# Copies of the next chunk's operand ahead of attention work, and one middle row behind the transpositions

### What does this kernel compute?

```python
for t in range(S):                                   # attention with decay, per head
    cur = np.einsum('bhd,bhe->bhde', u[None] * kt, vt)
    y[:, :, t] = np.einsum('bhd,bhde->bhe', rt, state + cur)
    state = wt[:, :, :, None] * state + np.einsum('bhd,bhe->bhde', kt, vt)
...
X = np.fft.fft(np.fft.fft(x, axis=1), axis=2)        # tokens, then channels
u = x + np.real(X)
un = (u - mu) / np.sqrt(var + 1e-06)
x = u + np.maximum(un @ w_ch1, 0.0) @ w_ch2
...
h = gelu(x @ w_in); uu, v = halves of h              # second MLP
out = x + (uu * (w_sg @ layernorm(v) + b_sg)) @ w_out
```

### What was edited?

ScalarE and VectorE write the high and low parts of the next chunk's operand before the attention unit of the same step, not after it; this concerns steps 11 and 12 of chunk 0 (chunk 2 has no attention units). On TensorE, the middle row of batch 1 is multiplied after the three transpositions that follow the channel transform, not before them; batch 0 keeps its order. All waits and all arithmetic are as before.

```diff
--- before.py
+++ after.py
@@ -827,14 +827,14 @@
                         turn_rows(n // 2)
                     if n % 2 == 0 and f == 5:
                         load_mirrored(n // 2)
+                    if n % 2 == 0 and f >= KF - 1:
+                        for t in range(TT)[:1] if f < KF else range(TT)[1:] if f == KF else ():
+                            high_u(n + 1, t)
                     if n < 2:
                         attend((n, f, 0))
                         attend((n, f, 1))
                     if n == 1 and KF - 2 <= f <= KF:
                         fold_high(1, f - (KF - 2))
-                    if n % 2 == 0 and f >= KF - 1:
-                        for t in range(TT)[:1] if f < KF else range(TT)[1:] if f == KF else ():
-                            high_u(n + 1, t)
 
 
             prepare(0)
@@ -1159,6 +1159,9 @@
                         dve.wait_ge(s_hh, n * KF + (f + 1))
                         dve.scalar_tensor_tensor(HL[:, f % HSLOT, :], hidden_bank(n, f), 0.0,
                                                  HH[:, f % HSLOT, :].bitcast(F32), ALU.max, ALU.subtract).then_inc(s_hl, 1)
+                    if n % 2 == 0 and f >= KF - 1:
+                        for t in range(TT)[:1] if f < KF else range(TT)[1:] if f == KF else ():
+                            low_u(n + 1, t)
                     if n < 2:
                         attend((n, f, 0))
                         attend((n, f, 1))
@@ -1168,9 +1171,6 @@
                         fold_low(1, f - (KF - 1))
                     if n % 2 == 0:
                         rest_of_spectrum(n, f)
-                    if n % 2 == 0 and f >= KF - 1:
-                        for t in range(TT)[:1] if f < KF else range(TT)[1:] if f == KF else ():
-                            low_u(n + 1, t)
                 if n == CHUNKS - 1:
                     for t in range(2):
                         x3_low(0, t)
@@ -1515,13 +1515,19 @@
 
 
 
-                for q in range(KD - 1):
-                    last = channels(PS[0:2, middle_bank[b], 0:DW], slice(HALF, NT), q, KD - 2)
-                last.then_inc(s_fr, 1)
+                def middle_row():
+                    for q in range(KD - 1):
+                        last = channels(PS[0:2, middle_bank[b], 0:DW], slice(HALF, NT), q, KD - 2)
+                    last.then_inc(s_fr, 1)
+
+                if b == 0:
+                    middle_row()
                 for t in range(TT):
                     if b == 0 and t == 2:
                         pe.wait_ge(s_mr, 1)
                     transpose_u(2 * b, t)
+                if b:
+                    middle_row()
                 if b == 0:
                     attend(("channels", 6))
```

### What did one profiled run look like?

One profiled execution on the slowest core, in us unless ns is written; L12 is line 12 of the kernel. 1 busy time (PEld: TensorE's weight loads), 2 busy tenths in 40 slices (PEclk: granted clock), 3 DMA queues, 4 the chain that ended last, 5 costly groups with the idle time before them and its releaser, 6 DMA issues.

```text
span 424.9 us, 10448 instructions
## 1 busy us (share of the span) xinstructions
PE 395.5 (93%) x4324; PEld 374.8 (88%) x4324; DVE 262.6 (62%) x523; ACT 169.5 (40%) x349; POOL 151.0 (36%) x165
## 2 busy tenths in 40 slices
PE   1766879999999999999999999999999999999997
PEld 1755768889898899999989999999899999899996
DVE  4987769899646574456644434124796762796762
ACT  3788455676241665113341121112564220565210
POOL 2999431989602571002000206672026010026000
PEclk9999999999999999999999999999999999999999
DMA  7991237654434000000041484530000002000002
GB/s 248 416 408 58 78 150 239 236 167 135 131 140 141 1 4 2 2 2 2 2 168 57 135 365 104 156 114 2 0 2 1 2 17 95 1 0 2 0 20 93
DMA packets 13080, 41.36 MB, mean 97 GB/s; under 512 B 1512, under 2 KB 5610, under 8 KB 12266
## 3 DMA queue, kind: packets, MB, share of 16 engines
q1 hardware_dynamic: 9648, 24.16, 17.2%
q0 software_dynamic: 1008, 13.01, 7.9%
q10 hardware_dynamic: 2378, 3.54, 2.4%
HBM read 37.16 MB, written 4.72 MB: 99 GB/s over the span
## 4 chain that ended last, share of the span: by engine, by line
PE 85%; POOL 4%; issue 3%; ACT 3%; DVE 2%; DMA 2%; SPq 0%; POOLq 0%; DVEq 0%; ACTq 0%
PE PS L1338 23%; PE PS L1340 22%; PE PS L1339 22%; PE PS L1366 4%; PE PS L1422 3%; POOL R L508 3%; PE PS L1433 2%; DMA R<-r_dram 2%; PE PS L1400 1%; POOL WP L493 1%; PE PS L1539 1%; PE PS L1387 1%; PE PS L1370 1%; PE PS L1490 1%; ACT RM L683 1%
## 5 line engine op out<-in xcount | busy, mean ns | idle before, releaser
L1160 DVE SCALAR_TENSOR_TENSOR HL<-PS,HH 128x384 fp32r<-128x384 f32 x48 | 26.7, 556 | 78.1 <-ACT HH L823 78.1
L823 ACT ACTIVATE HH<-PS 128x384 fp32r<-128x384 f32 x48 | 23.6, 491 | 93.2 <-PE PS L1340 93.2
L1338 PE MATMUL PS<-W2H,HH 128*128 128x384 f32 x144 | 49.7, 345 | 0.0
L1340 PE MATMUL PS<-W2H,HL 128*128 128x384 f32 x144 | 48.2, 335 | 0.0
L1339 PE MATMUL PS<-W2L,HH 128*128 128x384 f32 x144 | 48.2, 334 | 0.0
L1338 PE MATMUL PS<-UTH,W1H 128*128 128x384 f32 x138 | 47.8, 346 | 0.4 <-DVE UTL L1125 0.4
L1340 PE MATMUL PS<-UTH,W1L 128*128 128x384 f32 x138 | 46.2, 335 | 0.0
L1339 PE MATMUL PS<-UTL,W1H 128*128 128x384 f32 x138 | 46.2, 334 | 0.0
L508 POOL TENSOR_TENSOR R<-R,WP 128x384 f32<-128x384 f32 x40 | 40.0, 1003 | 10.0 <-ACT UR L685 5.5
L973 DVE TENSOR_TENSOR KW<-KW,WP 128x384 f32<-128x384 f32 x40 | 32.9, 824 | 8.7 <-PE PS L1366 8.2
L1340 PE MATMUL PS<-SGH,ZL 128*128 128x384 f32 x96 | 32.1, 334 | 0.0
(11 more groups left out here) (164 smaller groups left out, 981.0 us busy)
## 6 DMA issues: line engine op xcount, KB each, us to landing
KW<-kw_dram SPq DMA_DIRECT2D x6, 768.0 KB, 6.2
RAW<-w_dram SPq DMA_DIRECT2D x12, 384.0 KB, 4.5
R<-r_dram SPq DMA_DIRECT2D x8, 384.0 KB, 5.9
V<-v_dram SPq DMA_DIRECT2D x8, 288.0 KB, 6.9
W1H<-w_dram POOLq DMA_DIRECT2D x1, 2304.0 KB, 9.6
W2H<-w_dram POOLq DMA_DIRECT2D x1, 2304.0 KB, 9.7
SGH<-w_sgt_dram POOLq DMA_DIRECT2D x1, 2304.0 KB, 11.7
RAW<-w_sgt_dram SPq DMA_DIRECT2D x6, 384.0 KB, 3.3
```

The lines of the kernel that those rows point to most:

```text
L823: act.activation(HH[:, f % HSLOT, :], hidden_bank(n, f), ACT.Relu).then_inc(s_hh, 1)
L1160: dve.scalar_tensor_tensor(HL[:, f % HSLOT, :], hidden_bank(n, f), 0.0, HH[:, f % HSLOT, :].bitcast(F32), ALU.max, ALU.subtract).then_inc( ...
L1338: pe.matmul(dst, lh, rh, start=start, stop=False)
L1340: return pe.matmul(dst, ll, rh, start=False, stop=stop)
```

### How fast was the old version?

| | before |
|---|---|
| median of 3 runs | 427.4 us (426.18 to 428.06) |
| the profiled execution's own time | 426.95 us |
| its span | 424.9 us |
| TensorE matmul (PE) busy | 395.5 us, 93% |
| VectorE (DVE) busy | 262.6 us, 62% |
| ScalarE (ACT) busy | 169.5 us, 40% |
| GpSimd (POOL) busy | 151.0 us, 36% |
| granted TensorE clock | 0.9 or more of full speed in all 40 slices |
| chain that ended last | PE 85%, POOL 4%, issue 3%, ACT 3%, DVE 2%, DMA 2% |

### What happened to the run time?

Change in run time: -0.52%.

The changed kernel takes 425.13 us (median of 22 runs, 423.83 to 427.79), the kernel before in the same series 427.71 us (425.62 to 430.44). The ratio is 0.9948, 95% interval 0.9932 to 0.9964: 2.2 us less, with an interval of 1.5 to 2.9 us. The ratio is worked out from all runs and not from the two medians, which lie 2.6 us apart. The profiled execution took 423.83 us, its span is 421.8 us against 424.9 us.

The account below looks back on a forecast made before the run. TensorE was taken to bound the kernel at both chunk boundaries, busy almost without a break. Gains of 0.5 + 0.6 = 1.1 us off 427.4 gave 426.3 us, range 425.0 to 427.9.

Parts of the forecast that it names:

- First stop: Start of chunk 1: TensorE idles 0.40 us for low parts delayed behind attention copies; moving the copies ahead gains 0.4 to 0.6 us.
- Second stop: Start of chunk 2: TensorE idles 0.73 us during high copies; batch 1's middle row fills that time, gaining 0.6 us.
- the sum: Gains at the starts of chunks 1 and 2 together: 0.5 + 0.6 = 1.1 us off 427.4.
- enough slack: Pairs 6 and 7: attention copies come about 2 us later, yet TensorE's first user finds them ready, under 1 us spare.
- way to the slower side: Levels of pairs 6 and 7: slack missing, TensorE waits about 1 us in two or three, giving 429 us; chance slower 0.07.

### Why was the prediction right?

**The main cause.** The change closes two stops of TensorE, at the starts of chunks 1 and 2 (a chunk is 384 tokens of the first MLP block). Measured from the first product of chunk 0 to the end of the execution, the kernel before takes 338.56 and 338.55 us in two profiles and the changed one 337.38 and 337.44 us: 1.15 us less, 0.27% of 427.7 us. Each part alone gives its share, 0.49 us for the copies and 0.69 us for the middle row, which add up to 1.18. These are distances in profiles; the whole times spread too far to show either part alone (ratios 1.0007 and 1.0004, each with an interval of some 0.0022 to either side).

**First stop, forecast 0.4 to 0.6 us.** The forecast was that the first product of chunk 1 waited for the low parts of its operand, these for the high parts, and these behind ScalarE's attention copies. It held: that product comes 0.55 us earlier after the first of chunk 0. With ScalarE's order alone changed, and VectorE's left as it was, it comes 0.55 us earlier as well, so the wait was ScalarE's. The stop also cost 0.1 us behind that product, so it was worth 0.66 us: by so much the time from chunk 0 to the end falls with ScalarE's order alone, 338.55 to 337.89. With only the copies of the second and third tile moved (step 12 of the chunk) the product comes as early; moving the first tile's copy (step 11) earned nothing.

**Second stop, forecast 0.6 us.** The forecast was that the middle row of batch 1, put behind the transpositions, would fill the time of the high copies. It held: with the middle row alone moved, 0.67 us less passed from the first product of chunk 1 to that of chunk 2, and 0.69 less from chunk 0 to the end. The third transposition waits a little for its centred rows (the nine take 1.36 us instead of 1.14), as had been forecast.

**What the sum left out.** The attention work that the change delays (head pairs 6 and 7) was forecast to find enough slack: its first user on TensorE does, but a later one doesn't. About 6 us into chunk 1 an attention product waits 0.17 us for VectorE's masked pick, and 0.2 us are lost. The cause is VectorE's order, not the later copies of ScalarE: in the changed kernel VectorE is busy with the sums of chunk 0 until 0.44 us after the input of its next low part is ready, and with ScalarE's order alone changed the product runs unbroken and 337.89 us remain to the end, against 338.07 with both engines' copies moved (one profile each). The forecast's way to the slower side, a delay through the levels of these pairs with waits of about 1 us, so exists at a fifth of one of its waits. Two small errors cancelled: the stops were worth 0.66 + 0.69 = 1.35 us against the 1.1 forecast, and 0.2 us came back. That the sum fits 1.15 us so closely is in part luck.

**Why the measured 2.2 us are more than 1.15 us.** The first series gave a ratio of 0.9948 (0.9932 to 0.9964), whose interval doesn't hold the 0.9973 that 1.15 us make; a second series of the same two kernels gave 0.9971 (0.9943 to 0.9999), or 1.2 us. Ahead of the first product of chunk 0, where both kernels have the same instructions, the unchanged kernel took 86.35 and 86.08 us, the changed one 84.42 and 87.79 us, and kernels with parts of the change between 85.49 and 89.07 us. Seen there were a granted clock of 0.50 for some microseconds in one profile and 1.00 at the same place in another of the same kernel, and a stop of 1.49 us in TensorE that no record explains and that the same kernel lacked the next time. The profiled execution of the changed kernel was the earliest of all, so 1.9 us of the 3.1 us between the two first spans come from there, 1.1 of them already by the 151st matmul (16.12 against 17.18 us). That the excess of the first series as a whole is such variation is argued from this and from the second series; no profile shows each of its runs, and a small effect of the change on that part can't be excluded.

The forecast of 426.3 us lay 1.2 us above the first median (425.13) and on the second (426.29). That it met the second so exactly is luck: over as few runs (12) the unchanged kernel gave a median of 426.52 us, and 427.64 over 35 others. In sum, the mechanism and the sizes of the two stops are shown; the size of the first measured difference is not accounted for in full.

### What carries over to other kernels?

Where an operand of the bottleneck engine is produced by two engines in a row, find the one whose order makes the wait, and reorder that one alone: here moving ScalarE's copies closed the stop, and moving VectorE's too cost 0.2 us later. Work that nobody waits for (here a small product of the bottleneck engine itself) belongs behind what another engine must answer. When a change is worth less than the executions differ by, compare distances between the same instructions in two profiles: here they repeated within 0.06 us where whole times spread over 4 us.

### What did the runs show of the hardware?

- A stop can cost TensorE more than its idle time in the profile. At the first stop 0.40 us are shown as idle, but the start-to-start distance was 145.75 - 145.01 = 0.74 us against 0.18 in the changed kernel, since the shown end of a matmul lies 0.34 us behind its start, and the next distance was 0.28 against 0.18: 0.66 us in all.
- In a run of 384-column fp32r products matmuls start 0.173 us apart (nine distances, 134.14 to 135.70 us of the kernel before). Each has a weight load of its own. The Trainium skill, "TensorE: Matmul & The Clock Gate", section "Back-to-back issue gap", gives columns / 2.4 + 2.5 ns for the isolated gap when warm, which makes an estimate of 162.5 ns. For a stream of weight loads and matmuls, as here, it gives about 81 ns at 128 columns and 131 ns at 512. The trace agrees with neither: 173 ns is 7% above the one and, at 384 columns, above even the 131 ns at 512, and the measurement decides.
- The granted clock fell in the attention part ahead of chunk 0 in one execution and not in another of the same kernel: it was 0.50 from 44 to 48 us, the level of 1.2 GHz, against 1.00. TensorE had not done less before the fall: it was busy 3.57 of the 6 us before, against 3.33 where the clock stayed. The same page of the Trainium skill, section "What's actually happening", names two states, 1.2 and 2.4 GHz. The trace agrees: by single microseconds the clock of that execution is 0.50 until 50 us, 0.80 in the next one and 1.00 in the one behind, so that the 0.70 of its stretch from 48 to 52 us is a mean over both levels.
